# Second layer of a fused attention and two-layer kernel in 6 token blocks of 384 instead of 8 of 288

**Trace summary.** One profiled execution on the slowest core, in us unless ns is written; L12 is line 12 of the kernel. 1 busy time (PEld: TensorE's weight loads), 2 busy tenths in 40 slices (PEclk: granted clock), 3 DMA queues, 4 the chain that ended last, 5 costly groups with the idle time before them and its releaser, 6 DMA issues.

```text
span 1016.8 us, 21688 instructions
## 1 busy us (share of the span) xinstructions
PE 978.1 (96%) x8000; PEld 955.4 (94%) x8000; DVE 588.3 (58%) x1286; ACT 316.0 (31%) x1111; POOL 174.9 (17%) x229
## 2 busy tenths in 40 slices
PE   4688999999999999999999999999999999999998
PEld 3588899999999899999999999999999999999998
DVE  6878775666666575656664555444444444444444
ACT  4354443434333343434343551111111111111111
POOL 4974410111101010101111870000000000000000
PEclk9999999999999999999999999999999999999999
DMA  8344221121211211211203540000101010101000
GB/s 234 112 150 131 90 83 49 38 90 59 71 60 48 68 58 50 77 54 38 89 19 119 161 122 26 20 29 15 32 13 34 9 37 7 39 3 43 4 19 23
DMA packets 33483, 61.63 MB, mean 61 GB/s; under 512 B 2752, under 2 KB 18304, under 8 KB 33408
## 3 DMA queue, kind: packets, MB, share of 16 engines
q1 hardware_dynamic: 33408, 60.61, 19.2%
HBM read 51.16 MB, written 9.44 MB: 60 GB/s over the span
## 4 chain that ended last, share of the span: by engine, by line
PE 91%; POOL 3%; DMA 2%; issue 1%; DVE 1%; SPq 1%; ACT 0%; DVEq 0%; ACTq 0%
PE ps L845 50%; PE ps L869 34%; POOL w_lo L354 2%; DMA w_raw<-w 2%; PE ps L768 2%; PE ps L804 2%; PE ps L785 1%; POOL w_hi L364 1%; PE ps L810 1%; PE ps L773 1%; PE ps L787 1%; DVE v_d_one L579 1%; SPq L226 0%; POOL probs_early L373 0%; SPq L231 0%
## 5 line engine op out<-in xcount | busy, mean ns | idle before, releaser
L845 PE MATMUL ps<-x_hi,w_hi 128*128 128x288 f32 x1280 | 385.2, 301 | 1.7 <-DVE gated L698 1.7
L845 PE MATMUL ps<-x_lo,w_hi 128*128 128x288 f32 x1280 | 378.3, 296 | 0.0
L845 PE MATMUL ps<-x_hi,w_lo 128*128 128x288 f32 x1280 | 376.8, 294 | 0.0
L869 PE MATMUL ps<-h_hi,w_hi 128*128 128x288 f32 x896 | 266.4, 297 | 5.5 <-DVE h_lo L688 5.5
L869 PE MATMUL ps<-h_hi,w_lo 128*128 128x288 f32 x896 | 263.7, 294 | 0.0
L869 PE MATMUL ps<-h_lo,w_hi 128*128 128x288 f32 x896 | 263.6, 294 | 0.0
L845 PEld LDWEIGHTS ps<-x_hi,w_hi 128*128 128x128 f32 x1280 | 240.4, 188 | 10.4 <-issue 5.6
L845 PEld LDWEIGHTS ps<-x_hi,w_lo 128*128 128x128 f32 x1280 | 241.3, 188 | 0.1
L845 PEld LDWEIGHTS ps<-x_lo,w_hi 128*128 128x128 f32 x1280 | 240.9, 188 | 0.0
L473 ACT CAST h_hi<-hidden 128x288 fp32r<-128x288 f32 x224 | 97.9, 437 | 385.9 <-DVE hidden L725 335.3
L688 DVE TENSOR_TENSOR h_lo<-hidden,h_hi 128x288 fp32r<-128x288 f32 x224 | 129.7, 579 | 106.9 <-ACT h_hi L473 103.6
(11 more groups left out here) (93 smaller groups left out, 751.0 us busy)
## 6 DMA issues: line engine op xcount, KB each, us to landing
w_raw<-w SPq DMA_DIRECT2D x68, 256.0 KB, 2.7
qk<-qk SPq DMA_DIRECT2D x30, 432.0 KB, 3.3
vsrc_one<-vsrc SPq DMA_DIRECT2D x29, 288.0 KB
y_t<-y_sb SPq DMA_DIRECT2D x8, 576.0 KB, 3.4
x_raw<-y_t SPq DMA_DIRECT2D x8, 576.0 KB, 4.5
vwin<-vwin SPq DMA_DIRECT2D x30, 153.0 KB
out_t<-y_sb SPq DMA_DIRECT2D x7, 576.0 KB, 3.4
qk_early<-qk SPq DMA_DIRECT2D x2, 432.0 KB, 7.7
```

Source lines behind the costliest of these rows:

```text
L845: mm = nc.tensor.matmul(out_ps, w[:, piece, 128 * k:128 * k + 128], (x_lo if low else x_hi)[half][:, k, :], start=(k == 0 and n == 0), sto ...
L869: mm = nc.tensor.matmul(banks[m], w[:, piece, 128 * m:128 * m + 128], (h_lo if low else h_hi)[c % 2][:, :], start=(c == 0 and n == 0), sto ...
```

**Starting point.**

| what | value |
|---|---|
| median of 3 runs | 1023.46 us |
| lowest and highest run | 1018.67 and 1024.61 us |
| span of the profiled execution | 1016.8 us |
| TensorE matmul busy | 978.1 us, 96% of the span, 8000 matmuls |
| TensorE weight load busy | 955.4 us, 94% |
| VectorE busy | 588.3 us, 58% |
| ScalarE busy | 316.0 us, 31% |
| GpSimd busy | 174.9 us, 17% |
| chain that ended last | TensorE 91% of the span |

**Task.**

```python
x = attn(q, k, v)                     # local window plus pooled attention: 2304 x 512
g = x @ w_gate                        # 512 x 1536
y = (g * (1.0 / (1.0 + np.exp(-g))) * (x @ w_val)) @ w_out
h = y @ w_in                          # second layer: 512 x 2048
out = (np.maximum(h, 0.0) + alpha * np.minimum(h, 0.0)) @ w_out2   # 2048 x 512
```

**Patch.** The second layer's tokens are taken in 6 blocks of 384. All its tiles and the parts of the banks that it uses get 384 columns, and the count of blocks in its loops and semaphores becomes 6. The first layer keeps its 8 blocks of 288, in tiles of which it uses 288 columns. The second layer's split input has its own tiles: one pair lies over the first layer's tiles, the other over space that the attention used. The first input block of the second layer now waits until two blocks of the first layer are stored, where it waited for one. One parameter of the program's construction, a scratch size, is smaller, which leaves space for the tiles.

```diff
+TB2 = 384
+NB2 = TOKENS // TB2
+ALL = NB + NB2
...
-        pre_ps = (gate_ps, val_ps)
-        y2_ps = [[bank(m)[:, 0:TB] for m in banks] for banks in ((6, 7, 2, 3), (0, 1, 2, 3))]
+        pre_ps = (bank(4)[:, 0:TB2], bank(5)[:, 0:TB2])
+        y2_ps = [[bank(m)[:, 0:TB2] for m in banks] for banks in ((6, 7, 2, 3), (0, 1, 2, 3))]
...
-        x_hi = [sb(f"x_hi{r}", [128, KC, TB], F32R) for r in range(2)]
-        x_lo = [sb(f"x_lo{r}", [128, KC, TB], F32R) for r in range(2)]
-        h_hi = [sb(f"h_hi{r}", [128, TB], F32R) for r in range(2)]
-        h_lo = [sb(f"h_lo{r}", [128, TB], F32R) for r in range(2)]
+        with ExitStack() as first_x:
+            x_hi = [sb(f"x_hi{r}", [128, KC, TB], F32R, where=first_x) for r in range(2)]
+            x_lo = [sb(f"x_lo{r}", [128, KC, TB], F32R, where=first_x) for r in range(2)]
+        with ExitStack() as second_x:
+            x2_hi_odd = sb("x2_hi_odd", [128, KC, TB2], F32R, where=second_x)
+            x2_lo_odd = sb("x2_lo_odd", [128, KC, TB2], F32R, where=second_x)
+        sb("x_space", [128, 4 * KC * TB])
+        h_hi = [sb(f"h_hi{r}", [128, TB2], F32R) for r in range(2)]
+        h_lo = [sb(f"h_lo{r}", [128, TB2], F32R) for r in range(2)]
...
-        gated = sb("gated", [128, TB])
-        hidden = [sb(f"hidden{r}", [128, TB]) for r in range(2)]
-        y_sb = sb("y_sb", [128, KC, TB])
+        gated = sb("gated", [128, TB2])
+        hidden = [sb(f"hidden{r}", [128, TB2]) for r in range(2)]
+        y_sb = sb("y_sb", [128, KC, TB2])
...
-        x_raw = sb("x_raw", [128, KC, TB])
+        x2_hi = [sb("x2_hi_even", [128, KC, TB2], F32R), x2_hi_odd]
+        x2_lo = [sb("x2_lo_even", [128, KC, TB2], F32R), x2_lo_odd]
+        x_raw = sb("x_raw", [128, KC, TB2])
...
         def second_layer(eng, token_block):
-            with eng.Fori(0, HALVES) as i:
+            with eng.Fori(0, NB2 // 2) as i:
                 for half in range(2):
                     token_block(i, half)
...
-            sp.wait_ge(y_stored, 16 * 2)
+            sp.wait_ge(y_stored, 16 * 3)
             load_x(0)
...
-                products(pre_ps[c % 2], 2 * c, half).then_inc(pre_ready, 1)
+                products(pre_ps[c % 2], 2 * c, (x2_hi[half], x2_lo[half])).then_inc(pre_ready, 1)
...
-    nc = bacc.Bacc("TRN2", target_bir_lowering=False, num_devices=1)
+    nc = bacc.Bacc("TRN2", target_bir_lowering=False, num_devices=1, dynamic_dma_scratch_size=2048)
```

More of the change, by code:

```diff
@@ L261, in load_x, with store_y @@
             def load_x(j):
-                sp.dma_start(x_raw[:, :, :], y_t[:, :, bass.ds(TB * j, TB)].rearrange("k p s -> p k s")).then_inc(x_in, 16)
-            def store_y(j, dst, col):
+                sp.dma_start(x_raw[:, :, :], y_t[:, :, bass.ds(TB2 * j, TB2)].rearrange("k p s -> p k s")).then_inc(x_in, 16)
+            def store_y(j, dst, col, width):
                 sp.wait_ge(y02_copied, 2 * j + 6)
                 sp.wait_ge(y13_copied, 2 * j + 6)
-                sp.dma_start(dst[:, :, bass.ds(TB * col, TB)].rearrange("k p s -> p k s"), y_sb[:, :, :]).then_inc(y_stored, 16)
+                sp.dma_start(dst[:, :, bass.ds(width * col, width)].rearrange("k p s -> p k s"), y_sb[:, :, 0:width]).then_inc(y_stored, 16)
             def load_pieces(first, end):
@@ L304, in _ @@
             with sp.Fori(1, NB - 2) as j:
-                store_y(j - 1, y_t, j - 1)
+                store_y(j - 1, y_t, j - 1, TB)
                 for k in range(PAIRS):
                     refill(j + 1, k)
-            store_y(NB - 3, y_t, NB - 3)
+            store_y(NB - 3, y_t, NB - 3, TB)
             for k in range(PAIRS):
@@ L314, in _ @@
                 load_piece2(j)
-            store_y(NB - 2, y_t, NB - 2)
-            sp.wait_ge(y_stored, 16 * 2)
+            store_y(NB - 2, y_t, NB - 2, TB)
+            sp.wait_ge(y_stored, 16 * 3)
             load_x(0)
@@ L319, in _ @@
                 load_piece2(j)
-            store_y(NB - 1, y_t, NB - 1)
+            store_y(NB - 1, y_t, NB - 1, TB)
             sp.wait_ge(y_stored, 16 * (NB + 1))
@@ L323, in _ @@
             load_x(1)
-            with sp.Fori(0, NB - 2) as j:
-                store_y(j + NB, out, j)
+            with sp.Fori(0, NB2 - 2) as j:
+                store_y(j + NB, out, j, TB2)
                 sp.wait_ge(x_lo_ready, KC * j + KC * (NB + 2))
                 load_x(j + 2)
-            store_y(2 * NB - 2, out, NB - 2)
+            store_y(ALL - 2, out, NB2 - 2, TB2)
             for m in range(KC):
                 sp.wait_ge(last_copied[m], 1)
-                sp.dma_start(out[m, :, TB * (NB - 1):], y_sb[:, m, :]).then_inc(y_stored, 16)
-            sp.wait_ge(y_stored, 16 * (2 * NB + KC))
+                sp.dma_start(out[m, :, TB2 * (NB2 - 1):], y_sb[:, m, :]).then_inc(y_stored, 16)
+            sp.wait_ge(y_stored, 16 * (ALL + KC))
         @block.gpsimd
@@ L455, in copy_out @@
                 for m in (2, 0):
-                    nc.scalar.copy(y_sb[:, m, :], banks[m]).then_inc(y02_copied, 1)
+                    nc.scalar.copy(y_sb[:, m, 0:banks[m].shape[1]], banks[m]).then_inc(y02_copied, 1)
             def first_weights_hi(j):
@@ L468, in weights_hi, with high_part @@
                 nc.scalar.copy(w_hi[:, j, :], w2_raw[:, j % STAGES2, :]).then_inc(w_hi_copied, 1)
-            def high_part(s, r):
+            def high_part(s, r, width):
                 act.wait_ge(hidden_ready, s + 2)
                 act.wait_ge(h_used, s + 1)
-                nc.scalar.copy(h_hi[r][:, :], hidden[r][:, :]).then_inc(h_hi_ready, 1)
+                nc.scalar.copy(h_hi[r][:, 0:width], hidden[r][:, 0:width]).then_inc(h_hi_ready, 1)
             def attention(a, half, p):
@@ L486, in split_loaded_x_hi @@
                 act.wait_ge(x_in, 16 * j + 16)
-                nc.scalar.copy(x_hi[half][:, k, :], x_raw[:, k, :]).then_inc(x_hi_ready, 1)
+                nc.scalar.copy(x2_hi[half][:, k, :], x_raw[:, k, :]).then_inc(x_hi_ready, 1)
             def first_block(i, half):
@@ L496, in first_block @@
                         act.wait_ge(hidden_ready, s + 1)
-                        nc.scalar.activation(gated[:, :], gate_ps, ACT.Tanh, scale=0.5).then_inc(tanh_ready, 1)
+                        nc.scalar.activation(gated[:, 0:TB], gate_ps, ACT.Tanh, scale=0.5).then_inc(tanh_ready, 1)
                     if p % 3 == 0 and c:
-                        high_part(s - 1, (c - 1) % 2)
+                        high_part(s - 1, (c - 1) % 2, TB)
                     if p == 3 and (half or isinstance(i, int)):
@@ L516, in first_block @@
                             split_loaded_x_hi(0, 0, c - 6)
-                high_part(s, (C1 - 1) % 2)
+                high_part(s, (C1 - 1) % 2, TB)
                 if not has_attention(i, half):
@@ L525, in second_block @@
                     s = STEPS1 + 2 * C2 * i + C2 * half + c
-                    high_part(s, c % 2)
+                    high_part(s, c % 2, TB2)
                     if c == 0:
@@ L535, in second_block @@
                     if 6 <= c < 6 + KC and half:
-                        with act.If(i < HALVES - 1):
+                        with act.If(i < NB2 // 2 - 1):
                             split_loaded_x_hi(j + 1, 0, c - 6)
@@ L542, in _ @@
             second_layer(act, second_block)
-            act.wait_ge(y_stored, 16 * 2 * NB)
+            act.wait_ge(y_stored, 16 * ALL)
             for m in (0, 2):
@@ L627, in copy_out @@
                 for m in (3, 1):
-                    nc.vector.tensor_copy(y_sb[:, m, :], banks[m]).then_inc(y13_copied, 1)
+                    nc.vector.tensor_copy(y_sb[:, m, 0:banks[m].shape[1]], banks[m]).then_inc(y13_copied, 1)
             def both(stage, k):
@@ L683, in split_loaded_x_lo, with low_part @@
                 dve.wait_ge(x_hi_ready, KC * j + KC * NB + k + 1)
-                nc.vector.tensor_tensor(x_lo[half][:, k, :], x_raw[:, k, :], x_hi[half][:, k, :].bitcast(F32), ALU.subtract).then_inc(x_lo_ready, 1)
-            def low_part(s, r):
+                nc.vector.tensor_tensor(x2_lo[half][:, k, :], x_raw[:, k, :], x2_hi[half][:, k, :].bitcast(F32), ALU.subtract).then_inc(x_lo_ready, 1)
+            def low_part(s, r, width):
                 dve.wait_ge(h_hi_ready, s + 1)
-                nc.vector.tensor_tensor(h_lo[r][:, :], hidden[r][:, :], h_hi[r][:, :].bitcast(F32), ALU.subtract).then_inc(h_lo_ready, 1)
+                nc.vector.tensor_tensor(h_lo[r][:, 0:width], hidden[r][:, 0:width], h_hi[r][:, 0:width].bitcast(F32), ALU.subtract).then_inc(h_lo_ready, 1)
             def first_block(i, half):
@@ L697, in first_block @@
                         dve.wait_ge(tanh_ready, s + 1)
-                        nc.vector.scalar_tensor_tensor(out=gated[:, :], in0=gated[:, :], scalar=1.0, in1=gate_ps,
+                        nc.vector.scalar_tensor_tensor(out=gated[:, 0:TB], in0=gated[:, 0:TB], scalar=1.0, in1=gate_ps,
                                                        op0=ALU.add, op1=ALU.mult).then_inc(gated_ready, 1)
@@ L702, in first_block @@
```

(24 more changed lines are left out.)

**Predicted.** TensorE was taken to bound the kernel where the change acts. 10.2 us off the second layer and 0.5 us back in the tail made about 9.7 us less: 1013.8 us, range 1008 to 1021 us.

**After the run.** Faster: a run takes 0.89% less time than it did.

| | before | after |
|---|---|---|
| median of 10 runs each, us | 1021.62 | 1014.13 |
| lowest and highest run, us | 1017.35, 1024.61 | 1009.92, 1016.85 |
| span of the profiled execution, us | 1016.8 | 1008.1 |
| matmuls | 8000 | 7232 |

The ratio is 0.9911, with a 95% interval of 0.9889 to 0.9934 (the two medians alone give 0.9927): the change makes the kernel 0.9% faster, clear of the noise and just inside 1%.

The account below looks back on a forecast made before the run.

Parts of the forecast that it names:

- TensorE alone bounds the layer: Second layer: matmuls follow without a pause, about 454 in every 60 us, while VectorE is busy half of that time.
- The extra cycles are a fixed cost per matmul: Second-layer matmuls: 32 cycles each beyond one per column at any width, so 133.3 ns at 288 columns and 173.3 at 384.
- a share of the columns: Rival, second-layer matmuls: 32 cycles per 288 columns, 177.8 ns at 384, layer stays 409.6 us; 1026.5 us with boundary stalls; no own chance.
- rounded up to a multiple of 64: Rival, second-layer matmul widths: 160 ns at 384 columns, kernel about 983 us; held unlikely, no chance in numbers.
- 10.2 us off the layer: Second layer: from 3072 matmuls of 133.3 ns, 409.6 us, to 2304 of 173.3 ns, 399.4 us.
- 0.5 us given back in the tail: Kernel's end: 0.57 us stall at the last step stays, last copy gains 0.1 us, last store a few tenths.
- No new stalls at block boundaries: Second layer's block boundaries: no stall before, copies get more room, loading and splitting stay beside TensorE; no cost.

**Why the prediction was right, and where its sizes were off.**

Cause of the outcome: each of the second layer's matmuls cost some 30 cycles of 2.4 GHz beyond one per column, 31 at 288 columns (132.9 ns from start to start) and 33 at 384 (173.8 ns), and wider blocks need 2304 of them in place of 3072. In the traces that took the layer from 410.6 to 402.4 us, of 1008 to 1017 us in all. The prediction named 1013.8 us and the median is 1014.13 us. That it came so close is in part luck: it took 9.7 us off a median of three runs, 1023.46 us, where ten runs gave 1021.62 us, and the medians fell by 7.5 us. A base that was 1.8 us too high and a gain that was 2.2 us too large made up for each other.

- **TensorE alone bounds the layer.** Held. Before and after, it is busy for 60.00 of 60 us in the middle of the layer, and its only wait there is about half a microsecond at the last step.
- **The extra cycles are a fixed cost per matmul.** Held between the two widths. The prediction had only one width to go by and assumed this, and it took the right one of three readings: had the cost been a share of the columns, the layer would not have changed; had widths been rounded up to a multiple of 64, 384 columns would have taken 160 ns. The trace after says 417 cycles, 384 + 33, where 288 columns took 288 + 31. It was an assumption that came true at these two widths, and not knowledge: where a kernel took many widths in turn, 288 columns cost 131.8 ns and 384 cost 175.4 ns, and by those two values the wider blocks would have brought less than 1 us. That it isn't the layout is shown too: with the width alone set back to 288, and the tiles' places, the scratch and the waits as in the change, the kernel took 1021.81 us, ratio 0.9987 (0.9966 to 1.0007).
- **10.2 us off the layer.** A little too much: 8.2 us in the traces. The distance before was taken from one step of 3.20 us, 133.3 ns. But steps of 3.20 and 3.18 us alternate, the mean over the layer is 132.9 ns, and 0.4 ns times 3072 is 1.2 us. After, 173.8 ns in place of the predicted 173.3 takes another 1.0 us. A mean over many steps would have avoided the first of the two.
- **0.5 us given back in the tail.** 0.2 us were: the stall at the last step shrank from 0.57 to 0.45 us because the 12 matmuls beside it grew more than the chain over VectorE and ScalarE, and the time after the last matmul's start grew from 3.3 to 3.5 us.
- **No new stalls at block boundaries.** Held: none appear among TensorE's waits after.

The fixed cost is not a law for all widths. With five blocks, four of 464 tokens and one of 448, the same reckoning promised 5.1 us more and gave none: 1016.59 us, ratio 0.9931, and 403.3 us for the layer. 464 columns cost 210.5 ns, 41 cycles beyond the columns. A sweep of widths in one kernel showed 28 to 31 cycles from 256 to 352 columns, growing to 42 at 448 and 45 at 464, and a floor of 111 to 112 ns at 240 and below. Issuing each matmul as two of 192 columns, which fall under that floor, therefore took 1131.28 us, ratio 1.104, and not the 1045 us of the reckoning. The prediction was right because the cost at 288 and at 384 was nearly the same in these two kernels; 384 is at or past the upper end of the stretch where it is. A small fixed cost with a share of some 6% of the columns fits the sweep as well, and whether it or a fixed cost that starts to grow is the truer picture isn't shown.

What the 31 to 33 cycles belong to: the four-byte operands, all but 6 of them. With the layer's high and low parts in bfloat16 a matmul took 6 cycles beyond its columns at 288, 384 and 464 alike, and the kernel 986.43 us with blocks of 384, ratio 0.9641 (0.9604 to 0.9678), faster than both kernels here. In bfloat16 going from 288 to 384 tokens is worth only 2.1 us of the layer in one trace of each, where 768 matmuls less at 6 cycles each are 1.9 us. So the gain of wider blocks in the layer follows what a matmul costs beyond its columns, and nothing else was seen there. The medians of these two kernels lie 6.1 us apart; some 4 us of that arose in the first 93 us of the two traces, ahead of the change, and why isn't shown. The number of weight columns isn't the reason: with 64 in place of 128, a four-byte matmul of 384 columns still took 175 ns. It sets the floor: 192 columns took 88.5 ns in place of 111.

Still open: which part of the four-byte path takes the 25 cycles or so that bfloat16 saves at 288 columns, and why they are more at wide matmuls (in bfloat16 it is 6 cycles at 464 too). Switching to bfloat16 changes the values that are streamed, the weights and the way they are loaded at once, and these were not tried apart. What it costs in accuracy isn't reported here.

**What to carry to other kernels.**

Where TensorE runs without a pause, measure the distance from start to start over whole steps, subtract the columns at the granted clock, and multiply the remainder by the number of matmuls that a wider tile saves. That is the whole gain as long as the remainder stays, less what its growth costs in the matmuls that are left: here 31 cycles times 768 are 9.9 us, 2 cycles more in each of 2304 took 1.9 back, and 8 us remained. Measure the remainder at the new width before widening further, since it grew from 31 to 41 cycles between 288 and 464 four-byte columns and ate the next step's gain. Splitting the same operands into high and low parts in bfloat16 lowered the remainder to 6 cycles and was worth three times as much as the wider block: 25.8 us of the layer against 8.2 (ratio 0.9641 together, 0.9911 for the width alone).

**What the runs showed of the hardware.**

- A four-byte matmul with 128 weight columns followed the one before it by 108 to 117 ns in the mean of a step, whether it streamed 160, 192 or 224 columns (111.7 ns at 192 over the whole layer with halved matmuls); with 64 weight columns 192 columns took 88.5 ns. Two matmuls in a row with the same weights loaded them twice.
- In bfloat16 the distances were 122.5, 162.5 and 195.8 ns at 288, 384 and 464 columns. The Trainium skill's page "TensorE: Matmul & The Clock Gate", section "Back-to-back issue gap", gives columns / 2.4 + 2.5 ns at the full clock, and these three rows agree with it to 0.1 ns. The section calls this the gap of a matmul by itself and says that it over-counts at large widths in a stream with weight loads, where it has about 131 ns at 512 columns. These rows are such a stream, and they agree with the formula and not with that: 464 columns took 195.8 ns. The four-byte distances (132.9, 173.8, 210.5 ns) are 10 to 15 ns longer than the formula.
- The time before the second layer varied about as much as the change brought: its first matmul started between 601.7 and 610.7 us in the traces of these kernels, which share their first layer. A change of 8 us shows in many runs or in the layer's own rows, not in one span against another.
